# Transposed convolution tiles through two matrices: each tile wholly through the first matrix, then wholly through the second, with full-height second products

**Trace summary.** One profiled execution on the slowest core, in us unless ns is written; L12 is line 12 of the kernel. 1 busy time (PEld: TensorE's weight loads), 2 busy tenths in 40 slices (PEclk: granted clock), 3 DMA queues, 4 the chain that ended last, 5 costly groups with the idle time before them and its releaser, 6 DMA issues.

```text
span 1189.9 us, 25364 instructions
## 1 busy us (share of the span) xinstructions
PE 1150.1 (97%) x10058; PEld 998.0 (84%) x10058; DVE 905.4 (76%) x1326; ACT 659.8 (55%) x1225; POOL 13.2 (1%) x20
## 2 busy tenths in 40 slices
PE   3889999999999999999999999999999999999997
PEld 2879999988888788887888799999888878888886
DVE  4788878778787787878778787786878778787752
ACT  3664656555565554656555465654656555565553
POOL 2100000000000000000000000000000000000000
PEclk9889999999999999999999999999999999999999
DMA  8412221111221112221111221112221112220110
GB/s 202 99 55 75 69 75 51 57 51 55 75 68 59 50 50 63 68 76 46 62 50 55 77 68 58 50 50 64 68 75 50 58 45 60 75 68 32 32 50 15
DMA packets 39110, 74.49 MB, mean 63 GB/s; under 512 B 6256, under 2 KB 14048, under 8 KB 39008
## 3 DMA queue, kind: packets, MB, share of 16 engines
q1 hardware_dynamic: 34992, 67.64, 18.7%
q0 software_dynamic: 2688, 4.20, 1.9%
q10 hardware_dynamic: 1328, 1.05, 0.3%
HBM read 24.10 MB, written 12.58 MB: 31 GB/s over the span
## 4 chain that ended last, share of the span: by engine, by line
PE 93%; DVE 2%; DMA 2%; ACT 2%; SPq 1%; issue 1%; ACTq 0%
PE h_bank L342 15%; PE h_bank L352 15%; PE h_bank L344 15%; PE out_a L369 10%; PE out_b L380 10%; PE out_a L373 10%; PE out_b L382 10%; PE out_a L371 10%; DMA w_in_raw<-in_w_in_rem 1%; DVE conv L598 1%; DVE g_low L620 0%; SPq L223 0%; DMA x_low<-x_low 0%; SPq L225 0%; DVE term L593 0%
## 5 line engine op out<-in xcount | busy, mean ns | idle before, releaser
L452 ACT ACTIVATE g_full<-h_bank 128x512 f32<-128x512 f32 (+1 forms) x528 | 311.9, 591 | 470.3 <-PE h_bank L352 469.5
L620 DVE TENSOR_TENSOR g_low<-g_full,g_high 128x512 fp32r<-128x512 f32 (+1 forms) x528 | 352.6, 668 | 255.9 <-ACT g_high L453 255.3
L342 PE MATMUL h_bank<-x_high,w_in_high 64*128 64x512 f32 (+1 forms) x1584 | 338.7, 389 | 14.7 <-issue 7.2
L344 PE MATMUL h_bank<-x_high,w_in_low 64*128 64x512 f32 (+1 forms) x1584 | 337.2, 387 | 0.0
L453 ACT ACTIVATE g_high<-h_bank 128x512 fp32r<-128x512 f32 (+1 forms) x528 | 313.4, 594 | 0.0
L352 PE MATMUL h_bank<-x_low,w_in_high 64*128 64x512 f32 (+1 forms) x1584 | 245.8, 387 | 3.0 <-DMA x_low<-x_low 3.0
L382 PE MATMUL out_b<-g_low,w_out_rem 64*128 64x512 f32 (+1 forms) x1056 | 243.9, 385 | 0.0
L380 PE MATMUL out_b<-g_high,w_out_rem 64*128 64x512 f32 (+1 forms) x1056 | 243.8, 385 | 0.0
L373 PE MATMUL out_a<-g_low,w_out_high 64*128 64x512 f32 (+1 forms) x1056 | 243.6, 385 | 0.0
L371 PE MATMUL out_a<-g_high,w_out_low 64*128 64x512 f32 (+1 forms) x1056 | 243.6, 385 | 0.0
L369 PE MATMUL out_a<-g_high,w_out_high 64*128 64x512 f32 (+1 forms) x1056 | 243.6, 385 | 0.0
(11 more groups left out here) (47 smaller groups left out, 402.4 us busy)
## 6 DMA issues: line engine op xcount, KB each, us to landing
x_win<-in_x_lanes SPq DMA_DIRECT2D x31, 528.0 KB, 3.4
x_high<-x_high SPq DMA_DIRECT2D x124, 128.0 KB, 2.7
x_low<-x_low SPq DMA_DIRECT2D x124, 128.0 KB, 3.0
out_lanes<-rows_out SPq DMA_DIRECT2D x32, 384.0 KB, 2.3
gen<-in_gen_lanes SPq DMA_DIRECT2D x16, 224.0 KB, 3.9
w_in_low<-w_in_raw POOLq DMA_DIRECT2D x4, 384.0 KB, 5.1
w_out_raw<-in_w_out_main POOLq DMA_DIRECT2D x4, 256.0 KB, 5.9
w_out_low<-w_out_raw POOLq DMA_DIRECT2D x4, 256.0 KB, 5.2
```

Source lines behind the costliest of these rows:

```text
L342: nc.tensor.matmul(h[r], w_in_high[rows, slot, cols], xh[rows, x_slot, n], start=slot == 0, stop=False)
L344: nc.tensor.matmul(h[r], w_in_low[rows, slot, cols], xh[rows, x_slot, n], start=False, stop=False)
L452: nc.scalar.activation(g_full[:, c % G_RING, n], h, ACT.Silu)
L620: nc.vector.tensor_tensor(g_low[:, s, n], g_full[:, s, n], g_high[:, s, n].bitcast(F32), ALU.subtract).then_inc(g_low_ready, 1)
```

**Old kernel.**

- median of 3 runs: 1192.91 us (1192.44 to 1193.62)
- profiled execution, its own time: 1191.73 us
- its span: 1189.9 us
- TensorE products busy: 1150.1 us, 97% of the span, 10058 products
- TensorE weight loads busy: 998.0 us, 84%
- VectorE busy: 905.4 us, 76%
- ScalarE busy: 659.8 us, 55%
- mean granted TensorE clock: 0.992 of full

**Reference program.**

```python
def _attn_ref(x, weight_gen) -> np.ndarray:      # x: 4 x 4096 x 192, weight_gen: 4 x 4096 x 8 x 7
    ...
    w = weight_gen - np.max(weight_gen, axis=-1, keepdims=True)
    w = np.exp(w)
    w = w / (np.sum(w, axis=-1, keepdims=True) + 1e-09)
    ...
    x_unf = x_pad[:, idx, :]                      # window of 7 rows ending at each row
    x_unf = x_unf.reshape(B, S, K, H, group)
    out = np.einsum('bshk,bskhg->bshg', w, x_unf)
    return out.reshape(B, S, D).astype(np.float32)

def _moe_ref(x, w_in, w_out) -> np.ndarray:      # 16384 rows; w_in 192 x 2048, w_out 2048 x 192
    h = x @ w_in
    g = h * (1.0 / (1.0 + np.exp(-h)))
    return (g @ w_out).astype(np.float32)
```

**Modification.** Each unit now goes through all 72 pairs of first products, then through all its second products. The second products use all 128 rows and one bank for the main channels (`out_a`, three for each chunk) and one for the rest (`out_b`, two for each chunk); the latter run as a group of their own behind the former. The freed banks lengthen the ring of hidden banks from four to six. `g_high` and `g_low` hold all 16 chunks, `g_full` six; `x_high` and `x_low` have one buffer instead of two. There are no copies and additions of two partial sums. VectorE does nine of the thirteen window operations of a later tile behind its 16 splits, and the four others between them. In unit 0 the first products of three chunk pairs are taken slot by slot, the weight pieces are loaded and rounded in another order, and 15 warm-up products after four window operations replace 26 after six. The unit's x is sent in two signalled parts (main rows, remaining rows) instead of one.

```diff
-    H_RING, G_RING = 4, 8
+    H_RING, FULL_RING = 6, 6
...
-    WARM_AFTER, WARM_PRODUCTS = 6, 26
+    WARM_AFTER, WARM_PRODUCTS = 4, 15
...
+    def chunk_of(j):
+        return j // PIECE * PIECE + j % 2 * (PIECE // 2) + j % PIECE // 2
...
-        x_high = [sb(f"x_high{b}", [P, 4, N], F32R) for b in range(2)]
-        x_low = [sb(f"x_low{b}", [P, 4, N], F32R) for b in range(2)]
-        g_full = sb("g_full", [P, G_RING, N])
-        g_high = sb("g_high", [P, G_RING, N], F32R)
-        g_low = sb("g_low", [P, G_RING, N], F32R)
-        part_a = sb("part_a", [P, N])
-        part_b = sb("part_b", [P, N])
-        sum_a = sb("sum_a", [P, N])
-        sum_b = sb("sum_b", [P, N])
+        x_high = sb("x_high", [P, 4, N], F32R)
+        x_low = sb("x_low", [P, 4, N], F32R)
+        g_full = sb("g_full", [P, FULL_RING, N])
+        g_high = sb("g_high", [P, CH, N], F32R)
+        g_low = sb("g_low", [P, CH, N], F32R)
         h_bank = [bank(f"h_bank{b}") for b in range(H_RING)]
-        out_a = [bank(f"out_a{b}") for b in range(2)]
-        out_b = [bank(f"out_b{b}") for b in range(2)]
...
-            def first_pair(unit, p, half, n, moved, wait_hidden=True):
...
-            def second_pair(unit, t, p, n, last_part=True, taken=False):
...
-            def unit_steps(unit, t, half, n, moved, before, taken=True):
...
+            def hidden_banks(p, n):
+                return [h_bank[(2 * p + r) % H_RING][:, n] for r in range(2)]
+            def slot_by_high(p, slot, n):
                 cols = slice(p * P, (p + 1) * P)
+                for w in (w_in_high, w_in_low):
+                    for rows, h in zip(ROW_HALVES, hidden_banks(p, n)):
+                        nc.tensor.matmul(h, w[rows, slot, cols], x_high[rows, X_SLOTS[slot], n],
+                                         start=slot == 0 and w is w_in_high, stop=False)
+            def slot_by_low(p, slot, n):
+                cols = slice(p * P, (p + 1) * P)
+                last = slot == SLOTS - 1
+                for rows, h in zip(ROW_HALVES, hidden_banks(p, n)):
+                    done = nc.tensor.matmul(h, w_in_high[rows, slot, cols], x_low[rows, X_SLOTS[slot], n], start=False, stop=last)
+                    if last:
+                        done.then_inc(h_ready, 1)
+            def wait_x(unit, slot, low):
+                if slot == 0:
+                    pe.wait_ge(x_low_ready if low else x_high_ready, unit * 2 + 1)
+                if slot == 1:
+                    pe.wait_ge(low_swapped if low else high_swapped, unit * MOVED + MOVED)
+                if slot == 2:
+                    pe.wait_ge(low_rem_moved if low else high_rem_moved, unit * MOVED + MOVED)
+            def first_products(unit, n, pairs=range(CHUNK_PAIRS)):
+                for p in pairs:
+                    if 2 * p >= H_RING:
+                        pe.wait_ge(g_high_ready, unit * CH + (2 * p + 2 - H_RING))
+                    for slot in range(SLOTS):
+                        if p == 0:
+                            wait_x(unit, slot, False)
+                        slot_by_high(p, slot, n)
+                    for slot in range(SLOTS):
+                        if p == 0:
+                            wait_x(unit, slot, True)
+                        slot_by_low(p, slot, n)
+            def sums_main(unit, n, hidden=range(CH), tile=None, last_part=True):
+                for j in hidden:
+                    c = chunk_of(j)
+                    start, stop = j == 0, j == CH - 1
+                    pe.wait_ge(g_low_ready, unit * CH + (j + 1))
+                    if start and tile is not None:
+                        pe.wait_ge(sums_turned, tile * 2 - 1)
+                    nc.tensor.matmul(out_a[:, n], w_out_high[:, c, :], g_high[:, j, n], start=start, stop=False)
+                    nc.tensor.matmul(out_a[:, n], w_out_low[:, c, :], g_high[:, j, n], start=False, stop=False)
+                    done = nc.tensor.matmul(out_a[:, n], w_out_high[:, c, :], g_low[:, j, n], start=False, stop=stop)
                     if stop and last_part:
+                        done.then_inc(sums_ready, 1)
+            def sums_rem(n, hidden=range(CH), tile=None, last_part=True):
+                for j in hidden:
+                    c = chunk_of(j)
+                    start, stop = j == 0, j == CH - 1
+                    if start and tile is not None:
+                        pe.wait_ge(sums_turned, tile * 2)
+                    nc.tensor.matmul(out_b[:, n], w_out_rem[:, c, :], g_high[:, j, n], start=start, stop=False)
+                    done = nc.tensor.matmul(out_b[:, n], w_out_rem[:, c, :], g_low[:, j, n], start=False, stop=stop)
                     if stop and last_part:
+                        done.then_inc(sums_ready, 1)
             def unit_0():
+                early = range(H_RING // 2)
+                for p in early:
                     if p % 2 == 0:
                         pe.wait_ge(w_in_split[p // 2], 16)
+                    if p == 0:
+                        wait_x(0, 0, False)
+                    slot_by_high(p, 0, LEFT)
+                wait_x(0, 0, True)
+                for p in early:
+                    slot_by_low(p, 0, LEFT)
+                for slot in range(1, SLOTS):
+                    wait_x(0, slot, False)
+                    for p in early:
+                        slot_by_high(p, slot, LEFT)
+                for slot in range(1, SLOTS):
+                    wait_x(0, slot, True)
+                    for p in early:
+                        slot_by_low(p, slot, LEFT)
+                first_products(0, LEFT, range(3, 4))
+                for n in (2, 3):
+                    pe.wait_ge(w_in_split[n], 16)
+                    first_products(0, LEFT, range(2 * n, 2 * n + 2))
+                for n in range(PIECES):
+                    pe.wait_ge(w_out_split[n], 16)
+                    sums_main(0, LEFT, range(n * PIECE, (n + 1) * PIECE), last_part=False)
+                pe.wait_ge(w_out_rem_split, PIECES)
+                sums_rem(LEFT, last_part=False)
             def pair(i):
+                sums_rem(WHOLE, tile=i * 2 - 1)
+                first_products(i * 2 + 1, WHOLE)
+                sums_main(i * 2 + 1, WHOLE, tile=i * 2)
+                sums_rem(WHOLE, tile=i * 2)
+                first_products(i * 2 + 2, WHOLE)
+                sums_main(i * 2 + 2, WHOLE, tile=i * 2 + 1)
...
             unit_0()
+            first_products(1, RIGHT)
+            sums_main(1, RIGHT)
+            sums_rem(RIGHT)
+            first_products(2, WHOLE)
+            sums_main(2, WHOLE, tile=1)
...
             pair(PAIRS - 1)
+            sums_rem(WHOLE, tile=TILES - 1)
...
+            def round_x(unit, n, slots=(X_MAIN, X_REM)):
+                for slot in slots:
+                    act.wait_ge(x_turned_ready, unit * 2 + (slot + 1))
+                    nc.scalar.activation(x_high[:, slot, n], x_turned[:, slot, n], ACT.Copy).then_inc(x_high_ready, 1)
+            def hidden(unit, j, n):
+                act.wait_ge(h_ready, unit * CH + (j + 1))
+                if j >= FULL_RING:
+                    act.wait_ge(g_low_ready, unit * CH + (j + 1 - FULL_RING))
+                h = h_bank[j % H_RING][:, n]
+                nc.scalar.activation(g_full[:, j % FULL_RING, n], h, ACT.Silu)
+                nc.scalar.activation(g_high[:, j, n], h, ACT.Silu).then_inc(g_high_ready, 1)
...
-            def copy_parts(t):
...
+            round_in(1)
+            round_in(2)
+            round_x(0, LEFT, (X_MAIN,))
+            act.wait_ge(x_high_ready, 1)
+            swap_halves(act, x_high, LEFT, 1, high_swapped)
+            round_x(0, LEFT, (X_REM,))
+            act.wait_ge(x_high_ready, 2)
+            move_rem(act, x_high, LEFT, 1, high_rem_moved)
             round_out(0)
-            round_in(1)
-            round_x(0, 0, LEFT)
-            act.wait_ge(x_high_ready, 1)
-            move_x(act, x_high[0], LEFT, x_high_moved[0])
+            round_in(3)
...
+            def unit_steps(unit, n, more=True):
+                for j in range(CH):
+                    hidden(unit, j, n)
+                if more:
+                    round_x(unit + 1, WHOLE)
...
-            def take_out(t):
...
-                dve.wait_ge(out_taken, t * 2 + 1)
-                nc.vector.transpose(rows_out[half][:, :, 0:DM], sum_a[:, :].rearrange("p (j n) -> p j n", n=L)
+                dve.wait_ge(sums_ready, t * 2 + 1)
+                nc.vector.transpose(rows_out[half][:, :, 0:DM], out_a[:, :].rearrange("p (j n) -> p j n", n=L)
                                     ).then_inc(sums_turned, 1)
-                dve.wait_ge(out_taken, t * 2 + 2)
-                nc.vector.transpose(rem_rows[:, :, :], sum_b[:, :].rearrange("p (j n) -> p j n", n=L)
+                dve.wait_ge(sums_ready, t * 2 + 2)
+                nc.vector.transpose(rem_rows[:, :, :], out_b[:, :].rearrange("p (j n) -> p j n", n=L)
                                     ).then_inc(sums_turned, 1)
...
```

(226 more changed lines are left out.)

201 lines of the change are left out of this document (47 added, 154 removed).

**After the run.**

| | before | after |
|---|---|---|
| median | 1192.99 us | 1190.2 us |
| runs | 20, 1190.55 to 1195.98 | 20, 1189.39 to 1192.17 |
| span of the profiled execution | 1189.9 us | 1188.0 us |
| weight loads and products | 10058 each | 7407 each |

The account below looks back on a forecast made before the run. The prediction took TensorE to bound the kernel where the change acts. Its terms, -5 +4 -1.3 -2, gave about -4 us, so 1189 us, range 1177 to 1202, with chances 0.50 faster, 0.20 within 0.2%, 0.30 slower.

Parts of the forecast that it names:

- full-height products: Second products, 80 a tile: each costs 0.002 us less than a pair of 64-row products, 0.16 us a tile, 5 us in all.
- changes of height: TensorE's switches between 64-row and full-height products, two a tile: 0.07 us each, 4 us lost in 64.
- the tail: Behind the last product: sums skip a ScalarE copy (0.63 us) and a VectorE addition (0.68 us), saving 1.3 us.
- the start: The two half tiles, where VectorE's convolution sets when tile 1 can start: earlier early products may save 2 us.
- the gaps at the loop's back edge: TensorE's loop: the gap of about 1.1 us in each four tiles stays as it was.
- strongest way to slower: Height changes drain TensorE for 0.2 us or more and half tiles wait on ScalarE: 1203 us; slower had chance 0.30.
- The waits for ScalarE in the half tiles: Phased half tiles at the start wait on ScalarE, 3 us, counted only in the slower case of 1203 us.
- ScalarE and VectorE fit into the phases: Inside a tile, six banks and 18.6 us of second products absorb ScalarE's 19.3 us of Silus; VectorE, 112 of 142 us, fits.

**Why the prediction was right in its total and wrong in its terms.**

The prediction was 1189 us, faster, out of four terms: full-height products -5 us, changes of height +4 us, the tail -1.3 us, the start -2 us. 1190.2 us was measured. That the total held is luck. In the profiled pair the first two terms came out 5 and 8 us worse than forecast, and the gaps at the loop's back edge (taken as unchanged), the start and the tail 7.4, 2.4 and 0.7 us better; these misses nearly cancelled.

**The main cause.** The redesign loses about 12 us to changes between 64-row and full-height products, two a tile: the steady tile went from 35.33 to 35.73 us. It wins about 14 us elsewhere: 7.4 us, 7.0 of them at the six back edges of TensorE's loop, 4.4 us in the start, 2.0 us behind the last product. These are figures of the profiled pair, whose spans differ by 2.0 us; the medians differ by 2.8 us. The loss is shown twice: with the second products made as 64-row products again, in the same phases, the tile fell from 35.73 to 35.33 us; with four changes a tile instead of two it rose to 36.14 us and the kernel to 1203.0 us. So one change costs 0.20 to 0.205 us.

**Full-height products would be 0.002 us cheaper than a pair of 64-row ones, -5 us: wrong.** The forecast was 0.231 us against 0.233, read off the warm-up products. Two rows of the changed kernel's stream, the second and the last of the 80 full-height products of a tile:

```profile
270.45 0.39 PE L408 MATMUL out_a<-g_high,w_out_low 128*128 128x512 f32 x1
288.57 0.40 PE L421 MATMUL out_b<-g_low,w_out_rem 128*128 128x512 f32 x1
```

That is 78 intervals of 0.232 us, as for the pairs (152 in 35.33 us). The tiles say the same: with pairs throughout and no change of height 35.33 us, in the changed kernel less its two changes (35.73 less 0.41) 35.32 us. The two forms cost the same, and the term is zero. The warm-up products did start closer together, 0.229 us apart by the trace's finer times; why is open, but they did not stand for the stream.

**A change of height costs 0.07 us, +4 us: three times too small.** It was read from one change, behind the warm-up, as one late start. The traces show two late starts at each change, about 0.1 us each, as the product behind the first one is late too. At 0.205 us, the 61 changes between 512-column products (31 into and 30 out of the second products) are 12.5 us. The starts behind the change had to be looked at too, not only the interval across it. The Trainium skill, "TensorEngine Tiling (Array Packing)", Key Properties, says that changing the tiling mode drains TensorE; the traces agree in that every change costs time, 0.205 us. The prediction's own strongest way to slower, 0.2 us or more a change, was the true price; it did not make the kernel slower, because the back edges, the start and the tail gave more than forecast. The waits for ScalarE in the half tiles, put at 3 us there, came too (3.0 us in three waits, against 2.3 us in two before).

**The gap at the loop's back edge stays: wrong.** The tiles that hold an edge were 1.3 to 1.8 us longer before and 0.1 to 0.6 us after. The traces hold the branch itself, under PEldq, TensorE's sequencer; its rows (shortest, median and longest in ns; the 83 ns are the last one, which is not taken) before, after, and with the branch moved behind the remaining sums:

```profile
L429 PEldq COMPARE_BRANCH  x7: 83/3436/3899, 249.0 to 1106.1; - x7
L476 PEldq COMPARE_BRANCH  x7: 83/4167/4427, 240.9 to 1100.9; - x7
L477 PEldq COMPARE_BRANCH  x7: 83/3608/3822, 248.7 to 1106.2; - x7
```

A taken branch lasts 3.3 to 4.4 us, and the products sent ahead of it cover part of that. Where 64-row products run ahead of it, the last of them starts 2.2 us behind the branch's start (248.99 and 251.21 us before). Where the main sums (`out_a`, full height, three products for each chunk) do, as in the changed kernel, it is 3.8 us at four edges (240.94 and 244.77 us at the first) and 4.1 us at two:

```profile
251.21 0.39 PE L382 MATMUL out_b<-g_low,w_out_rem 64*128 64x512 f32 x1
252.68 0.50 PE L342 MATMUL h_bank<-x_high,w_in_high 64*128 64x512 f32 x2 [1.07 <-issue]
...
244.77 0.40 PE L409 MATMUL out_a<-g_low,w_out_high 128*128 128x512 f32 x1
245.54 0.50 PE L420 MATMUL out_b<-g_high,w_out_rem 128*128 128x512 f32 x1 [0.37 <-issue]
```

A 64-row pair is four instructions with its loads, a full-height product two, and both take 0.232 us. So 2.2 us hold 38 products and loads and 3.8 us hold 33, a nearly fixed number of instructions, and sparse ones cover more of the branch. Moving the branch behind dense products brought the gaps back (1196.6 us), and moving it behind the remaining sums (`out_b`, full height, two products for each chunk) removed them (1188.0 us): there it came 4.2 us ahead and lasted at most 3.8 us. The Trainium skill, "Runtime: NRT & Kernel Launch", Instruction fetch mechanics, says that a taken branch out of the sequencer's window forces a DMA fetch before execution can go on; the trace agrees with a 16 KB instruction transfer at 250.06 us, 1.1 us behind the branch, in front of a product that starts at 252.68 us. Such a transfer begins 0.9 to 2.1 us behind every taken branch, also where no gap is left.

**The tail saves 1.3 us: too small, 2.0 us.** The copy and the addition of `out_b` were counted. The turn of `out_a` was not: before, its 0.70 us stood behind both additions; now it runs while the remaining sums (`out_b`) are still being made. With a ScalarE copy and a VectorE operation for each of the two banks put back for the last tile alone, the kernel took 1192.0 us, a ratio of 1.000 to the kernel before.

**The start saves 2 us: right in sign.** It was 4.4 us in the profiled pair. Part of it goes with the clock; the stretch from 70 to 90 us, before and after:

```profile
70.00:90.00 20.00, 16.93 (x148) 14.04 (x146) 15.77 (x26) 12.69 (x25) 0.00 (x0) 0.83 0.14 42
```

```profile
70.00:90.00 20.00, 18.61 (x156) 14.84 (x156) 17.97 (x26) 15.04 (x29) 0.00 (x0) 1.00 0.28 89
```

Before, TensorE stood idle for 1.4, 1.8 and 1.3 us (until 68.0, 72.8 and 75.5 us), and the granted clock was at 1.2 GHz for 6.8 us from 74.1 us; after, it stood idle for 0.7 us twice (until 74.6 and 75.8 us) and the clock stayed at 2.4 GHz. At the lower clock pairs started every 0.427 us instead of 0.232, so 5.4 us of it with products cost 2.5 us, an estimate. This term varies: in the three other kernels with the same products in the start, unit 3's first Silu came at 112.4 to 114.3 us, in the profiled one at 112.0 us, which makes the gain 2.2 to 4.4 us. No run took the start apart, so how it divides stays open.

**ScalarE and VectorE fit into the phases: right.** In the steady tile no product waits for either: TensorE is busy for 35.73 us of 35.73, and the 80 full-height products, which need their results, keep their 0.232 us.

**What to carry to other kernels.**

Before grouping products to save instructions or buffers, price each change of product height from several changes in a trace, over at least two starts behind it, and count them: here 61 times 0.205 us was more than any single gain. Where TensorE's stream runs in a loop, put the back edge behind the stretch with the fewest instructions a microsecond; the same products in the same order took 1196.6 or 1188.0 us, with 8.0 us of the difference at the six edges. When a large change moves little, split the time at landmarks of work done (a unit's first Silu, the last product) and look at the small stretch behind the last product as closely as at the stream.

**What the runs showed of the hardware.**

- A change between 64-row pairs and full-height products costs 0.205 us by the length of a tile, as two starts late by about 0.1 us each; by the starts themselves it is 0.197 us into 64-row pairs and 0.208 us into full-height products.
- A 64-row pair and a full-height product of 512 columns both start every 0.232 us.
- A taken branch of TensorE's loop lasted 3.3 to 4.4 us, the one not taken 0.083 us. It was reached 2.2 us ahead of the last product sent before it where that stretch was dense, and 3.8 to 4.2 us where it was of full-height products.
- A tile was 1.1 to 1.9 us longer by a back edge behind dense products (3.7 us once, with the clock down) and at most 0.65 us behind full-height ones: behind the remaining sums, with the branch 4.2 us ahead, 0 at all six edges; behind the main sums, in the changed kernel, 0.4 to 0.6 us at the four edges with the branch 3.8 us ahead, 0.1 and 0.2 us at the two with 4.1 us. Why a taken branch lasted longer there (3.9 to 4.4 us against 3.3 to 3.8) was not tried.
